# A fused attention and expert kernel: the order of the first heads' preparation and search

### What does this kernel compute?

```python
# q, k, v: (2, 8, 576, 64) float32
scores = scale * np.matmul(q, k.transpose(0, 1, 3, 2))
kth = np.partition(scores, -32, axis=-1)[..., -32:-31]
scores = np.where(scores >= kth, scores, -1e9)
attn = softmax(scores)                       # over the last axis
x = (attn @ v) as rows of (1152, 512)
# top-1 experts, 8 of them, with 288 slots each
out[i] = gate_w[i] * (relu(x[i] @ w1[e]) @ w2[e])
# rational layer
h = out @ w_in
g = (a0 + a1*h + a2*h**2 + a3*h**3) / (1 + |b0|*|h| + |b1|*h**2 + 1e-6)
return g @ w_out
```

### What does the change do?

Keys of heads 2 to 7 are loaded in two transfers (2 and 3, then 4 to 7) instead of one. Head 3's keys and the second half of the first queries leave the prologue and are turned and copied in slots 0 and 1. VectorE searches head 0 (first maxima, first replacement, first lesser maxima) around `greater(1)`, and makes the low part of key 2, which GpSimd made. GpSimd makes all its constants ahead of its first sums. In slots 0 to 6 keys and queries are prepared ahead of the older heads' stages on TensorE and ScalarE, and in slots 2 to 6 on GpSimd. In every slot ScalarE copies the scores ahead of `short_of`, the step that subtracts them from the least kept one.

```diff
-        FIRST_K, FIRST_Q = 4, 2
+        FIRST_K, FIRST_Q = 3, 2
...
         def q_pieces(i):
 
             n, h = divmod(i, H)
+            if i in (0, 1):
+                return [(0, i, 1)]
             if h == 0:
                 return [(n, 1, 1)] if 0 < n < NT else []
             if n >= LAST:
                 return []
+            if n == 0:
+                return {4: [(1, 0, 0)], 5: [(1, 1, 0)], 7: [(1, 0, 1)]}.get(h, [])
             return {3: [(n + 1, 0, 0)], 4: [(n + 1, 1, 0)], 7: [(n + 1, 0, 1)]}.get(h, [])
...
             load_k(0, 0, 2)
             load_q(0)
-            load_k(1, 2, H)
+            load_k(1, 2, 4)
+            load_k(2, 4, H)
             load_v(0, 0, 2)
             load_v(1, 2, H)
...
             def slot(i):                       # GpSimd
                 n, h = divmod(i, H)
+                if 1 < i < H - 1:
+                    for g in k_heads(i):
+                        k_low(g)
                 if 0 <= i - 1 < NH:
                     max_parts(i - 1)
                 if i + 1 < NH:
                     less_greater(i + 1)
                 if h == 3 and 0 < n < NT:
                     sums(n - 1)
-                for g in k_heads(i):
-                    k_low(g)
+                if not 1 < i < H - 1:
+                    for g in k_heads(i):
+                        k_low(g)
                 if i + 2 < NH:
                     sum_pairs(i + 2)
...
-            for g in (2, 3):
-                k_low(g)
-                sum_pairs(g - 2)
-            less_greater(0)
             nc.gpsimd.memset(vn[:, :, :, D:DV], 1.0).then_inc(s_vo, 1)
             nc.gpsimd.memset(zeros[:], 0.0).then_inc(s_zm, 1)
-            k_low(FIRST_K)
...
             nc.gpsimd.memset(ohz[:, 0:E].bitcast(F32), 0.0).then_inc(s_sum0, 1)
+            sum_pairs(0)
+            less_greater(0)
+            k_low(FIRST_K)
+            sum_pairs(1)
...
             greater(0)                         # VectorE
+            of_greater(0, M1)
+            k_low(2)
             greater(1)
+            of_greater(0, R1)
+            of_lesser(0, L1)
             for i in range(NH + 1):
                 n, h = divmod(i, H)
-                of_greater(i, M1)
+                if i:
+                    of_greater(i, M1)
                 of_greater(i - 1, M3)
                 if h == 4 and n:
                     sums(n - 1)
-                of_greater(i, R1)
+                if i:
+                    of_greater(i, R1)
                 of_greater(i - 1, R3)
-                of_lesser(i, L1)
+                if i:
+                    of_lesser(i, L1)
...
             def slot(i):                       # ScalarE
                 n, h = divmod(i, H)
+                if i < H - 1:
+                    for g in k_heads(i):
+                        k_high(g)
+                if i + 2 < NH:
+                    scores_out(i + 2)
                 if 0 <= i - 2 < NH:
                     short_of(i - 2)
-                if i + 2 < NH:
-                    scores_out(i + 2)
+                if i < H - 1:
+                    for k_ in k_pieces(i):
+                        k_out(*k_)
+                    for q_ in q_pieces(i):
+                        q_out(*q_)
                 if i >= 3 and (i - 3) % XG == XG - 1 and i - 3 < LAST * H:
                     x_out((i - 3) // XG)
-                for g in k_heads(i):
-                    k_high(g)
+                if i >= H - 1:
+                    for g in k_heads(i):
+                        k_high(g)
...
             k_high(2)                          # ScalarE's prologue
             scores_out(0)
-            k_high(3)
+            k_high(FIRST_K)
             scores_out(1)
             k_out(2, 0)
             k_out(2, 1)
-            q_out(0, 0, 1)
-            q_out(0, 1, 1)
-            k_high(FIRST_K)
-            k_out(3, 0)
-            k_out(3, 1)
...
                 if 0 <= i - 3 < NH:            # TensorE's slot(i)
                     times_v(i - 3)
+                if i < H - 1:
+                    for k_ in k_pieces(i):
+                        k_turn(*k_)
+                    for q_ in q_pieces(i):
+                        q_turn(*q_)
                 if 0 <= i - 2 < NH:
                     turn_scores(i - 2)
                     less_max(i - 2)
                     drop(i - 2)
...
             k_turn(2, 0)                       # TensorE's prologue
             k_turn(2, 1)
-            q_turn(0, 0, 1)
-            q_turn(0, 1, 1)
-            k_turn(3, 0)
-            k_turn(3, 1)
```

More of the change, by code:

```diff
@@ L218, in fused @@
         ys = nc.dram_tensor("slots_out", (SLOTS + 1, DM), F32, kind="Internal").ap()
-        s_k = [sem(f"k_in{i}") for i in range(3)]
+        s_k = [sem(f"k_in{i}") for i in range(4)]
         s_q = sem("q_in")
@@ L428, in fused @@
         for what in (("k", 0, 0), ("k", 0, 1), ("q", 0, 0, 0), ("q", 0, 1, 0), ("k", 1, 0), ("k", 1, 1),
-                     ("k", 2, 0), ("k", 2, 1), ("q", 0, 0, 1), ("q", 0, 1, 1), ("k", 3, 0), ("k", 3, 1)):
+                     ("k", 2, 0), ("k", 2, 1)):
             next_use(*what)
@@ L468, in fused @@
         M1, R1, M2, R2, M3, R3, M4, L1, LR, L2, JOIN, FIN = range(12)
-        TK = {}
+        TK = {(0, M1): 1, (0, R1): 2, (0, L1): 3}
         for i in range(NH + 1):
@@ L472, in fused @@
                           (i - 1, JOIN), (i, L2), (i - 1, FIN)):
-                if 0 <= x < NH:
+                if 0 <= x < NH and (x, st) not in TK:
                     TK[x, st] = len(TK) + 1
@@ L558, in _ @@
             load_q(1)
-            load_k(2, H, 2 * H)
+            load_k(3, H, 2 * H)
             for c in range(DC):
@@ L767, in _ @@
             for bb in range(B):
-                pool.wait_ge(s_kl[1], 2 * H - 2)
+                pool.wait_ge(s_kl[1], 2 * H - 3)
                 other = slice((1 - bb) * HALF, (2 - bb) * HALF)
@@ L1248, in k_high @@
             def k_high(g):
-                act.wait_ge(s_k[0 if g < 2 else 1 if g < H else 2], 16)
+                act.wait_ge(s_k[0 if g < 2 else 1 if g < 4 else 2 if g < H else 3], 16)
                 if g >= KRING:
@@ L1528, in k_turn @@
                 use = USE["k", g, half]
-                if g < 2:
+                if g < 3:
                     pe.wait_ge(s_kl[0], g + 1)
                 else:
-                    pe.wait_ge(s_kl[1], g - 1)
+                    pe.wait_ge(s_kl[1], g - 2)
                 prep_in(use)
```

### What does the profiler show before the change?

One profiled execution on the slowest core, in us unless ns is written; L12 is line 12 of the kernel. 1 busy time (PEld: TensorE's weight loads), 2 busy tenths in 40 slices (PEclk: granted clock), 3 DMA queues, 4 the chain that ended last, 5 costly groups with the idle time before them and its releaser, 6 DMA issues.

```text
span 773.7 us, 15880 instructions
## 1 busy us (share of the span) xinstructions
PE 745.3 (96%) x5503; PEld 697.7 (90%) x5503; DVE 663.3 (86%) x1682; ACT 499.9 (65%) x911; POOL 383.2 (50%) x550
## 2 busy tenths in 40 slices
PE   7899999999999989899999999999999999999998
PEld 5788899898888888799999999999998998999996
DVE  3999999999999999986767666767679999988885
ACT  6677777656667776466454444445578878777674
POOL 4746665545457786446000000000369879666764
PEclk9999999999999999999999999999999999999999
DMA  9840000800000303004657675769740002001001
GB/s 188 196 150 14 2 16 1 215 19 16 14 3 15 110 2 110 2 1 161 221 166 236 179 262 164 242 175 258 168 149 28 1 1 82 1 0 40 3 1 41
DMA packets 59853, 70.63 MB, mean 91 GB/s; under 512 B 21858, under 2 KB 39522, under 8 KB 59780
## 3 DMA queue, kind: packets, MB, share of 16 engines
q1 hardware_dynamic: 58340, 64.98, 29.5%
q0 software_dynamic: 1440, 4.72, 1.8%
HBM read 55.53 MB, written 14.16 MB: 90 GB/s over the span
## 4 chain that ended last, share of the span: by engine, by line
PE 54%; DVE 30%; issue 7%; POOL 4%; ACT 3%; DMA 1%; DVEq 0%; SPq 0%; POOLq 0%; ACTq 0%
PE bank L1757 14%; PE bank L1758 14%; PE bank L1759 14%; DVE best L900 9%; DVE pairs L902 6%; PE bank L1617 3%; DVE best L921 3%; DVE pairs L883 3%; DVE pairs L919 3%; DVE r L1206 2%; PE bank L1593 2%; PE bank L1583 2%; DMA k_rows<-in_k 1%; PE bank L1677 1%; DVE joined L930 1%
## 5 line engine op out<-in xcount | busy, mean ns | idle before, releaser
L1206 DVE RECIPROCAL r<-c 128x384 f32<-128x384 f32 x48 | 122.4, 2550 | 16.5 <-POOL c L836 15.9
L1279 ACT ACTIVATE probsT<-bank 96x768 f32<-96x768 f32 x72 | 58.1, 807 | 90.6 <-PE bank L1600 88.2
L900 DVE MAX8 best<-pairs 128x8 f32<-128x288 f32 x288 | 115.3, 440 | 0.0
L1617 PE MATMUL bank<-v_rows,probsT 96*128 96x65 f32 (+1 forms) x960 | 105.7, 263 | 2.6 <-ACT probsT L1279 2.3
L1617 PEld LDWEIGHTS bank<-v_rows,probsT 96*128 96x128 f32 (+1 forms) x960 | 102.0, 181 | 6.8 <-ACT probsT L1279 5.6
L902 DVE MATCH_REPLACE8 pairs<-best,pairs 128x288 f32<-128x288 f32 x216 | 94.1, 440 | 0.0
L806 POOL DMA_INDIRECT x_rows_of_others<-slots_out,slot_index_of_others x3 | 4.4, 1477 | 180.5 <-DMA slots_out<-y_blocks 179.8
L1420 ACT ACTIVATE hTh<-bank 128x288 fp32r<-128x288 f32 x64 | 26.3, 411 | 102.5 <-PE bank L1759 100.6
L698 POOL TENSOR_TENSOR pairs<-scores 128x288 int32<-128x288 int32 x72 | 57.6, 800 | 65.7 <-ACT scores L1265 65.4
L1088 DVE TENSOR_TENSOR wl<-raw,wh 128x1024 fp32r<-128x1024 f32 x60 | 72.9, 1217 | 17.2 <-ACT wh L1387 17.2
L1757 PE MATMUL bank<-xTh,wh 128*128 128x288 f32 x256 | 75.7, 296 | 1.0 <-issue 0.7
(11 more groups left out here) (188 smaller groups left out, 2234.3 us busy)
## 6 DMA issues: line engine op xcount, KB each, us to landing
raw<-in_moe_w SPq DMA_DIRECT2D x15, 2048.0 KB, 9.0
slots_in<-zeros SPq DMA_DIRECT2D x18, 256.0 KB
raw<-in_moe_w_in SPq DMA_DIRECT2D x8, 512.0 KB
slot_rows<-slots_in SPq DMA_DIRECT2D x28, 144.0 KB, 8.8
slots_out<-y_blocks SPq DMA_DIRECT2D x28, 144.0 KB, 8.1
v_rows<-in_v SPq DMA_DIRECT2D x16, 144.0 KB, 4.7
out_rows<-out_rows SPq DMA_DIRECT2D x9, 256.0 KB, 2.0
q_rows<-in_q SPq DMA_DIRECT2D x8, 256.0 KB, 3.1
```

The lines of the kernel that those rows point to most:

```text
L900: ins = nc.vector.max(best, cur)
L1206: nc.vector.reciprocal(rS[x][:], cS[x][:]).then_inc(s_d2, 1)
L1279: nc.scalar.activation(pT[x % 2][:], turned(x)[0:KP, 0:KJ * P], ACT.Exp, scale=SCALE).then_inc(s_ex, 1)
L1617: last = nc.tensor.matmul(dst[r_, :], pT[x % 2][:, j * P + r_.start:j * P + r_.stop], vn[:, bb * H + h, j, :], start=(j == 0), stop=(j == ...
```

### What were the times without the change?

| | before |
|---|---|
| time, median of 3 | 777.88 us (777.29 to 779.7) |
| profiled execution | 775.52 us, span 773.7 us |
| PE busy | 745.3 us, 96% |
| DVE busy | 663.3 us, 86% |
| ACT busy | 499.9 us, 65% |
| POOL busy | 383.2 us, 50% |
| granted TensorE clock | 0.999 |

### What happened to the run time?

Change in run time: -0.57%.

| | before | after |
|---|---|---|
| median of 20 runs each | 777.14 us (774.68 to 779.82) | 772.15 us (771.5 to 779.11) |
| profiled execution | 775.52 us, span 773.7 us | 771.76 us, span 770.0 us |
| PE busy | 745.3 us, 96% | 746.1 us, 97% |
| DVE busy | 663.3 us, 86% | 663.5 us, 86% |
| ACT busy | 499.9 us, 65% | 502.0 us, 65% |

The ratio of the times is 0.9943, with a 95% interval of 0.993 to 0.9955: about 4.4 us less.

The account below looks back on a forecast made before the run. VectorE's top-k search was taken as the bound, its start passing to the end one for one. 2.9 us up to the first replacement and 0.34 us for the third scores, 3.2 us off 777.88, gave 774.7 us, range 773.2 to 777.6.

Parts of the forecast that it names:

- The bound: Attention part: VectorE's top-k search has hardly a gap, so an earlier start of the uninterrupted search passes to the end one for one.
- The start: Before the uninterrupted search: first maximum from 11.76 to about 10.2 us, second from 13.85 to 12.3; 3.2 us in all.
- 2.9 up to the first replacement: VectorE's start: the replacement of L902 begins at about 12.7 us instead of 15.61, 2.9 us earlier.
- 0.34 for the third scores: VectorE's start: turned keys for head 2 come early enough to remove the 0.34 us wait for the third scores.
- the sum: Start of the search: 2.9 us up to the replacement and 0.34 us for the third scores, given as 3.2 us.
- The copy of scores: Every slot: ScalarE's front 0.45 us later; exponentials slipping 0.1 us over 72 slots would make 782 us; not expected.
- Slack in the first slots: Slots 2 to 6: about 3.5 us of ScalarE and 3.3 of GpSimd work against VectorE's 4.4, so keys stay ahead.
- the time taken off: Whole kernel: 3.2 us gained, from a starting median of 777.88 us (first 3 runs), to reach 774.7 us.

### Why was the prediction wrong in size, and where it was right?

In what follows a maximum is the step with which VectorE begins the search of a head (the larger of each pair of columns), and its start is the ruler; there are 72, from head 0 to head 71. At full clock means a mean granted clock of TensorE of 1.0; a fall is a stretch of some microseconds at the lower of its two levels (0.50 in the rows).

**The bound.** The argument was that VectorE's top-k search sets the pace, so that an earlier start of the unbroken search passes to the end. This is shown. Maxima of successive heads are 4.41 us apart in both kernels, VectorE is busy 100.00 of 100 us in the middle, and a delay of 3.0 us put into the first search of the new kernel made the last maximum 3.09 us and the span 3.0 us later.

**The start.** I forecast 3.2 us: 2.9 up to the first replacement, 0.34 for the third scores. In the two profiled executions, neither with a fall, the first replacement began 2.69 us earlier (15.61 to 12.92 us) and the third maximum 3.12 us earlier. That mechanism was right. The lead comes in steps. 1.31 us are there at the first maximum: this is the split of one load of six heads. With that alone the old kernel's first and fourth maxima came 1.05 us earlier, and with one load again the new kernel's first maximum came 1.24 us later. The larger part, 1.81 us, comes between the second and the third maximum, whose distance fell from 4.56 to 2.75 us. Of it 0.48 us is the search of head 0 ahead of the second maximum, by its removal. The other 1.33 us agree with two waits that are gone, 0.94 us for GpSimd's subtraction and 0.34 us for the third scores; but no run undid GpSimd's new order, key 2's move to VectorE or the shorter prologue alone, so this part is read from the waits and not shown by a run. By the fourth maximum another 0.3 us had come (3.41 us in all) that the sum lacked; part of it is a 0.15 us wait for GpSimd in the old kernel that I had left out.

Some luck is in how near 3.2 comes. The profile that the forecast was read from has the longest wait for the load of six heads, 1.70 us, of seven executions with that wait (0.54 to 1.70 us). Over five executions with the old start and two with the new one the mean lead at the fourth maximum is 3.0 us, not 3.4.

**The copy of scores.** I named it as the strongest way to a slower kernel, since it makes ScalarE later in each slot. It did no harm and gained 0.28 us: in the tile that mixes both batches the 0.78 us step ahead of the copy had made VectorE wait, one step of 4.68 us instead of 4.40. With the copy alone moved in the old kernel that step took 4.40 us, and with it moved back in the new one 4.69. With this, the full lead in the profile is 3.8 us.

**Slack in the first slots.** I argued that keys stay ahead because ScalarE has about 3.5 us and GpSimd 3.3 us of work a slot against 4.4. For the new kernel it came out that keys stay ahead, but not for that reason. With the preparation put back behind the older heads, the work being the same, VectorE waited 1.29, 0.57, 0.72 and 0.86 us at heads 7 to 10 and the kernel took 775.76 us. The first wait came at full clock; a fall behind it may have a part in the others. Totals per slot were too coarse; order within the slot decided. So the earlier place in the slots did not speed up the old kernel's steady part; it kept what the shorter prologue had gained from being lost again.

**The step that failed: the time taken off.** The prediction subtracted the gain of a profile without a fall from a median of 777.88 us, although the profiled execution of the same kernel took 775.52 us. So it put the change's effect on the 2.4 us between them at nothing, without a reason. They are mostly TensorE's clock, and the change removed most of that cost. Counted over the timed runs of the two unchanged kernels whose clock is on record (for the old kernel this leaves out the 20 of the first comparison):

| | runs | mean clock 1.0 | their median | all runs' median |
|---|---|---|---|---|
| before | 105 | 25 | 775.33 us | 777.74 us |
| after | 26 | 17 | 771.79 us | 772.15 us |

At full clock the change gains 3.5 us, near the forecast. Falls of the clock then cost the old kernel 2.4 us in the median and the new one 0.4. By the first comparison's median of the old kernel, 777.14 us, its share is 1.8 us. A mean clock of 0.996 or less, at which the old kernel's median was 778.0 us or more, had 59 of its 105 runs but 2 of the new kernel's 26. So the main cause of the outcome is the earlier start of VectorE's search, 3.4 us in the pair of profiles and 3.0 us in the mean, with 0.3 us from the copy; the remainder, some 1.5 us in the median, is the clock. The 2.5 us between the forecast of 774.7 and the measured 772.15 us are then these: 0.7 us by which the median of the first three runs lay too high, 0.3 to 0.5 us of gain at full clock that the sum lacked, and 1.3 to 1.5 us of the clock. Without the last the time would have lain inside the range.

Why the clock falls less often in the new kernel is only partly settled. Profiles of the old kernel, and of variants of it that are unchanged up to there, show falls at four places: behind a gap of TensorE of 2.04 us ahead of the second scores (VectorE then waited 1.09 us instead of 0.34), in slots 4 and 5 behind a stretch with 3.55 us of TensorE work in 5 (a wait of 1.15 us), at the start of the third tile (1.2 us of waits), and for nearly 8 us where the experts begin (2.2 us). None of these is enough by itself: in another execution of the old kernel, with a gap of 2.06 us and the same thin stretches, no fall came. In the new kernel the gap is 0.25 us and the stretch of 25 to 30 us has 4.83 us of work in 5; the third tile starts as thinly as before. Neither of its profiled executions fell. But filling the early gap of the old kernel changed nothing in how many runs fell, and filling slots 2 to 7 kept VectorE waiting for scores, so that it told nothing of this.

Other kernels were timed only on some occasions, and on different occasions the same old kernel had 3 of 19 to 7 of 17 runs at full clock; so the shares of the new kernel's variants are a hint. Few runs at full clock had: one load (0 of 8), the search order put back (1 of 8), the preparation late (1 of 12), and a bare delay of 1 us (1 of 8). The copy moved back had 5 of 7, beside the 0 of 8 of one load. How often the clock falls thus seems to depend also on where the work lies in time, not on one part of the change. The Trainium skill, on its page "TensorE: Matmul & The Clock Gate", section "HAM oscillation — how this bites in real kernels", says that waits of TensorE in the middle of a kernel can bring the clock down; its example has waits for a DMA of about 3 to 5 us. The traces agree in kind, with shorter waits: after an idle time of 1.95 us the granted clock of the new kernel with one load was 0.65 and then 0.50, and in a variant of the old kernel it was 0.62 from 12 to 16 us, where a gap of 2.04 us ended at 12.69; after one of 2.06 us in another execution it stayed at 1.00.

### What carries over to other kernels?

When one engine has no gap for hundreds of microseconds, look for the first moment it runs unbroken: what you save ahead of it arrives at the end in full, and such savings lie in the order of what feeds it (one big load whose first third is wanted, a 0.8 us step ahead of a copy). When a prologue is shortened, the moved work must be placed early in the slots, not just fit by its sum. And when the median of a kernel lies above its profiled execution, look at each run's mean clock before forecasting: a change can then gain more than its critical path shows, and one can split the two by comparing runs at equal clock. A lead read from one pair of profiles should be held against a second profile of each kernel: here it moved by 0.8 us.

### What did the runs show of the hardware that was not expected?

One kernel, unchanged, had mean granted clocks from 0.991 to 1.0 over 105 runs, and its time followed them: medians of 775.33 us at 1.0, 776.86 at 0.997 to 0.998, 778.01 at 0.995 to 0.996 and 779.09 at 0.993 and less. Ten of the profiled executions here have a fall, five of them one where the experts begin. One fall cost nothing at 20 to 24 us in the kernel with 3 us of delay, 1.4 us at the third tile's start, and 2.2 us where the experts begin, in an execution in which it lasted nearly 8 us.

The landing of the early load of six heads moves between executions, and the first scores with it: in seven profiled executions of kernels with that load and the same work ahead of the first maximum, ScalarE waited 0.54 to 1.70 us for it and the maximum began between 11.05 and 12.08 us. Behind it TensorE's gap ahead of the second scores was 1.00 to 2.06 us in the six of them without a longer fill; with the load split it was 0.24 or 0.25 us.
